# Rational stage of a fused attention, rational-unit and expert kernel: second product turned round, reciprocal in PSUM, square terms from ScalarE

## The chip, the cores and the metric

One core of a Trainium2 chip. The time is the device time of one execution in microseconds (us). The kernel before was run three times: 1206.87, 1207.54 and 1207.93 us, median 1207.54.

## The reference

Three stages in a row: a gated linear attention gives x (3072 tokens x 384); the middle one, the rational stage, passes it through a layer whose activation is a quotient of two polynomials; the last sends each token to one of eight experts.

```python
h = x @ w_in                       # 3072 x 384 by 384 x 2048
P = a[0] + a[1] * h + a[2] * h2 + a[3] * h3
Q = 1.0 + np.abs(b[0]) * np.abs(h) + np.abs(b[1]) * h2
g = P / (Q + 1e-06)
x2 = g @ w_out                     # 2048 x 384
...
do_compute = x2 @ w_skip > 0
e_idx = np.argmax(x2 @ w_gate, axis=1)
```

## The kernel before

The change touches only the rational stage, `_rational_phase`. It goes through 6 groups of 512 tokens, and in each group through 16 units: a unit f is 128 of the 2048 hidden columns. Group 0, the pairs of groups 1 to 4 and group 5 are the same code (`groups`); from group 1 on each group also carries the routing of the group before it, piece by piece in fixed units. The order on each engine is that in which the code is written: every engine has its own loop, and semaphores tie them together. There is no scheduler.

A unit passes these steps (names as in the code, lines as in the profile):

- TensorE (PE): `first_product`, h transposed, nine matmuls of 512 columns into one of two PSUM banks pH (L1597 to L1599). Products are split in a rounded high part and a low rest, so each product is three.
- ScalarE (ACT), `front`: Abs of h (L1378), Identity with scale and bias, a3 h + a2 (L1379), and the linear term of Q (L1382). `back`, one unit behind: Ln (L1388) and Exp (L1390), the reciprocal of Q as exp(-ln Q). `round_g`, two units behind: the cast g_hi (L1396).
- GpSimd (POOL): quad, the product that completes Q - 1 (L1330), and two units behind the rest g_lo (L1322).
- VectorE (DVE), `front`: two Horner steps with h read from pH (L1468, L1469); the second frees pH (`h_used`). `back`, one unit behind: one Newton step on the reciprocal (L1476, L1477) and the last product that gives g (L1478); all its tensors lie in SBUF.
- PE: `second_product`, four units behind (LAG = 4): for each of four blocks of 128 tokens three matmuls, g stationary and w_out moving, 384 columns, into four banks pA (L1610 to L1612).

Routing of the group before: in unit 3 ACT takes the four pA into `rows` (`evacuate`, L1404); in units 5 and 6 PE transposes rows into pX and ACT copies them back as x2T (`copy_rowsT`, L1369); unit 7 PE computes the logits (L1576); unit 8 DVE chooses the expert (`choose`, L1490 to L1506); unit 10 PE counts ranks (L1584 to L1587); unit 11 DVE sets the slots (`settle`, L1514 to L1529); unit 12 POOL scatters the rows, four indirect DMAs (L1312). The next group's x is rounded by ACT (L1364) and split by DVE (L1484) in unit 13. On SP's queue `store` writes rows to the output once they are copied.

Which piece stands behind which is set by the loop bodies. ACT's, in one unit:

```python
front(n, f)
if f >= 1 or route:
    back(*behind(n, f, 1))
if f >= 2 or route:
    round_g(*behind(n, f, 2))
```

and `round_g` begins with `act.wait_ge(g_ready, u + 1 + RT)`, which is met once DVE has written g of that same unit.

## Time and profile before

| | |
|---|---|
| median of the runs | 1207.54 us |
| the profiled execution, span | 1204.7 us |
| first to last matmul of the rational stage's products | 534.1 to 1069.2 us |
| busy over the span: PE, DVE, ACT, POOL | 778.3, 967.7, 641.4, 652.4 us |
| mean granted TensorE clock over the span | 0.872 |

The profile lists one execution. Its time is given as the span, from the first to the last instruction; an execution's own device time also holds what lies around the span. A row of a timeline is start, duration, engine, line, operation, written tile <- read tiles, and in brackets how long the engine stood idle before and what released it. Instructions of one engine overlap a little, so the distance of two starts can be shorter than the first one's duration.

### The profile page before, as it was taken

How to read it: one execution, taken by the hardware profiler on the slowest of the kernel's cores; microseconds unless marked ns; L12 is line 12 of the kernel's file. 1: busy time of each engine (PE TensorE's matmuls, PEld its weight loads, DVE VectorE, ACT ScalarE, POOL GpSimd, SP SyncE). 2: the span in 40 equal slices, each digit the busy share in tenths (PEclk: the TensorE clock that was granted, in tenths of full speed). 3: DMA queues.
4: the chain of work that ended last, by engine and by line, in shares of the span. 5: the costliest groups of instructions: out<-in, count | busy, mean ns of one | idle time of the engine just before them, and what ended most of it. 6: DMA issues, size and time to landing. Idle time of an engine off the chain costs nothing. (4 is left out here: it accounts for less than half of the span.)

```text
span 1204.7 us, 14780 instructions
## 1 busy us (share of the span) xinstructions
PE 778.3 (65%) x4658; PEld 687.0 (57%) x4659; DVE 967.7 (80%) x1110; ACT 641.4 (53%) x912; POOL 652.4 (54%) x580
## 2 busy tenths in 40 slices
PE   0000274637534834938889889879889889852996
PEld 0000254527533833926778769768769769751875
DVE  4759959976787468619999998988999999955873
ACT  4123280327224333628778767667668677642772
POOL 0731846989889703016654554554555555524653
PEclk9999977658766966979999899898999899885999
DMA  6200102222103122420000000000000000046690
GB/s 196 79 7 4 75 4 95 98 50 85 24 17 100 50 52 105 132 67 1 1 27 27 1 27 27 0 28 26 0 26 26 0 1 27 0 152 232 239 331 19
DMA packets 65877, 74.03 MB, mean 61 GB/s; under 512 B 33744, under 2 KB 57808, under 8 KB 63376
## 3 DMA queue, kind: packets, MB, share of 16 engines
q1 hardware_dynamic: 53520, 67.67, 16.8%
q10 hardware_dynamic: 9984, 4.72, 1.6%
q0 software_dynamic: 2304, 0.81, 0.3%
q8 instruction: 31, 0.51, 0.2%
q14 instruction: 38, 0.31, 0.1%
HBM read 61.77 MB, written 17.75 MB: 66 GB/s over the span
## 5 line engine op out<-in xcount | busy, mean ns | idle before, releaser
L1330 POOL TENSOR_TENSOR habs<-lin,habs 128x512 f32<-128x512 f32 x96 | 140.0, 1458 | 114.8 <-ACT lin L1382 114.2
L1322 POOL TENSOR_TENSOR g_lo<-g,g_hi 128x512 fp32r<-128x512 f32 x96 | 128.4, 1338 | 120.9 <-ACT g_hi L1396 120.5
L1597 PE MATMUL pH<-xT_hi,w_in_hi 128*128 128x512 f32 x288 | 126.7, 440 | 66.9 <-DVE g L1469 48.9
L911 PE MATMUL pT<-ident,tilde 128*96 128x128 f32 x192 | 31.9, 316 | 206.4 <-DVE tilde L760 200.1
L1610 PE MATMUL pA<-w_out_hi,g_hi 128*128 128x384 f32 x384 | 135.7, 353 | 15.2 <-ACT rows L1404 11.5
L911 PEld LDWEIGHTS pT<-ident,tilde 128*96 128x96 f32 x192 | 24.4, 147 | 211.0 <-issue 141.8
L1611 PE MATMUL pA<-w_out_lo,g_hi 128*128 128x384 f32 x384 | 133.9, 349 | 0.0
L1612 PE MATMUL pA<-w_out_hi,g_lo 128*128 128x384 f32 x384 | 133.3, 347 | 0.0
L1478 DVE SCALAR_TENSOR_TENSOR g<-g,coef,lin 128x512 f32<-128x512 f32 x96 | 124.0, 1292 | 3.4
L1599 PE MATMUL pH<-xT_hi,w_in_lo 128*128 128x512 f32 x288 | 120.6, 419 | 0.0
L1598 PE MATMUL pH<-xT_lo,w_in_hi 128*128 128x512 f32 x288 | 120.0, 417 | 0.0
L1396 ACT CAST g_hi<-g 128x512 fp32r<-128x512 f32 x96 | 59.1, 616 | 107.3 <-DVE g L1478 107.3
L861 PE MATMUL pS<-qT,kT 96*128 96x128 f32 x384 | 67.5, 335 | 67.2 <-DVE probs L766 60.5
L1597 PEld LDWEIGHTS pH<-xT_hi,w_in_hi 128*128 128x128 f32 x288 | 57.6, 200 | 92.0 <-DVE g L1469 62.8
L1476 DVE SCALAR_TENSOR_TENSOR lin<-habs,inv 128x512 f32<-128x512 f32 x96 | 104.8, 1092 | 5.2 <-ACT inv L1390 5.0
L1477 DVE SCALAR_TENSOR_TENSOR lin<-lin,inv 128x512 f32<-128x512 f32 x96 | 97.7, 1017 | 3.3
L861 PEld LDWEIGHTS pS<-qT,kT 96*128 96x128 f32 x384 | 60.4, 241 | 69.3 <-DVE probs L766 61.7
L1610 PEld LDWEIGHTS pA<-w_out_hi,g_hi 128*128 128x128 f32 x384 | 76.4, 199 | 22.5 <-ACT rows L1404 10.8
L1468 DVE TENSOR_TENSOR g<-g,pH 128x512 f32<-128x512 f32 x96 | 65.2, 679 | 17.9 <-ACT g L1379 17.7
L1611 PEld LDWEIGHTS pA<-w_out_lo,g_hi 128*128 128x128 f32 x384 | 76.1, 198 | 4.4
L1382 ACT ACTIVATE lin<-habs,coef 128x512 f32<-128x512 f32 x96 | 78.1, 813 | 0.0
L1378 ACT ACTIVATE habs<-pH 128x512 f32<-128x512 f32 x96 | 57.1, 595 | 39.3 <-PE pH L1599 34.9
(219 smaller groups left out, 2272.7 us busy)
## 6 DMA issues: line engine op xcount, KB each, us to landing
expert_raw<-in_moe_w_dram SPq DMA_DIRECT2D x16, 1536.0 KB, 8.3
...
```

Of the source, the lines that this page charges most:

```text
L861: last = T.matmul(pS[hh][:, i * P:(i + 1) * P], kTf[:, cols], qTf[:, cols], start=True, stop=True)
L1322: nc.gpsimd.tensor_tensor(g_lo[:, f % RG, :], g[:, f % RG, :], g_hi[:, f % RG, :].bitcast(f32), ALU.subtract).then_inc(g_split, 1)
L1330: nc.gpsimd.tensor_tensor(quad[:, t, :], lin[:, t, :], habs[:, t, :], ALU.mult).then_inc(quad_ready, 1)
L1476: link(V.scalar_tensor_tensor(e, quad[:, t, :], 1.0 + EPS, r, ALU.add, ALU.mult))
L1477: link(V.scalar_tensor_tensor(e, e, 2.0, r, ALU.subtract, ALU.mult))
L1478: V.scalar_tensor_tensor(g[:, f % RG, :], g[:, f % RG, :], coef[:, 0:1], e, ALU.add, ALU.mult).then_inc(g_ready, 1)
L1597: T.matmul(pH[f % 2][:, :], w_in_hi[:, k, fs], xT_hi[:, par, k, :], start=(k == 0), stop=False)
L1598: T.matmul(pH[f % 2][:, :], w_in_hi[:, k, fs], xT_lo[:, par, k, :], start=False, stop=False)
L1599: last = T.matmul(pH[f % 2][:, :], w_in_lo[:, k, fs], xT_hi[:, par, k, :], start=False, stop=(k == KD - 1))
L1610: T.matmul(pA[t][:, 0:DM], g_hi[:, f % RG, ts], w_out_hi[:, f, :], start=(f == 0), stop=False)
L1611: T.matmul(pA[t][:, 0:DM], g_hi[:, f % RG, ts], w_out_lo[:, f, :], start=False, stop=False)
L1612: last = T.matmul(pA[t][:, 0:DM], g_lo[:, f % RG, ts], w_out_hi[:, f, :], start=False, stop=(f == NF - 1))
```

## The change

- The square term of Q comes from ACT: `front` now writes Abs(|b0| h) (L1396 of the new code), Square(root h) (L1397) with root the square root of |b1|, and Identity last (L1399); POOL adds the two. The root is made once, by six small instructions on ACT and DVE.
- Ln writes a buffer of its own (L1405), Exp writes the reciprocal into PSUM, two banks pR (`invert`, L1412).
- DVE's five instructions of a unit stand in a new order (`unit`): scaling of unit u-1 by the reciprocal (L1507), square of unit u (L1511), Newton product of u-1 in pR (L1514), second Horner step of u (L1517), last product of u-1, which gives g (L1520).
- ACT's loop body is now log, round_g, invert, front.
- The second product has w_out stationary and g moving: three blocks of 128 output columns, 512 tokens wide, three banks pA (L1676 to L1678). Its result is already transposed, so ACT (two blocks) and DVE (one) evacuate it straight into x2T, and PE transposes it to rows, one block of 128 tokens in each of units 4 to 7 through the one bank pX (L1631), from which ACT copies rows.
- The logits move to unit 8, the choice of the expert is spread over units 8 and 9, settling over 10 and 11, the scatters over units 12 to 15. On PE the routing now stands between first and second product.

```diff
-        habs = arena("habs", free[1], [RT, GT])
-        lin = sb("lin", [P, RT, GT])
-        quad = habs
-        inv = sb("inv", [P, RT, GT])
-        err = lin
+        quad = arena("quad", free[1], [RT, GT])
+        hsq = sb("hsq", [P, RT, GT])
+        logq = sb("logq", [P, 2, GT])
+        num = sb("num", [P, 2, GT])
...
-        pA = [pb(f"pA{n}") for n in range(TT)]
-        pX = [pb(f"pX{n}") for n in range(2)]
+        pA = [pb(f"pA{n}") for n in range(KD)]
+        pR = [pb(f"pR{n}") for n in range(2)]
+        pX = pb("pX")
...
-        ROUTE_T, ROUTE_LOGITS, ROUTE_PICK, ROUTE_RANK, ROUTE_PLACE, NEXT_X = 5, 7, 8, 10, 11, 13
+        ROUTE_T, ROUTE_LOGITS, ROUTE_PICK, ROUTE_RANK, ROUTE_PLACE, NEXT_X = 4, 8, 8, 10, 11, 13
+        ROUTE_DONE = 2
+        SCATTERS = ((0,), (1,), (2,), (3,))
+        ACT_KS, DVE_KS = (0, 2), (1,)
...
-                    pool.wait_ge(lin_ready, u + 1)
-                    nc.gpsimd.tensor_tensor(quad[:, t, :], lin[:, t, :], habs[:, t, :],
-                                            ALU.mult).then_inc(quad_ready, 1)
+                    pool.wait_ge(terms_ready, u + 1)
+                    nc.gpsimd.tensor_tensor(quad[:, t, :], quad[:, t, :], hsq[:, t, :],
+                                            ALU.add).then_inc(quad_ready, 1)
                     if f >= 2 or route:
                         split(*behind(n, f, 2))
-                    if route and f == ROUTE_PLACE + 1:
-                        scatter(n - 1, 1 - par)
-                    if route and f == NF - 1:
-                        pool.wait_ge(scattered[1 - par], stores_before(n - 1, 1 - par) * TT * 16 + TT * 16)
-                        pool.sem_inc(scatters_done, 1)
+                    if route and f > ROUTE_PLACE:
+                        scatter(n - 1, 1 - par, SCATTERS[f - ROUTE_PLACE - 1])
+                    if route and f == ROUTE_DONE:
+                        landed(n, par)
...
+            act.wait_ge(coef_ready, 2)
+            nc.scalar.activation(root[:, 1:2], root[:, 0:1], ACT.Ln).then_inc(coef_ready, 1)
+            act.wait_ge(coef_ready, 3)
+            nc.scalar.activation(root[:, 1:2], root[:, 1:2], ACT.Exp, scale=0.5).then_inc(coef_ready, 1)
+            act.wait_ge(coef_ready, 7)
...
+            def copy_rows(n, par, t):
+                act.wait_ge(rows_transposed, n * TT + t + 1)
+                if t == 0:
+                    act.wait_ge(out_stored[par], stores_before(n, par) * 16 + 16)
+                    act.wait_ge(scatters_done, n + 1)
+                nc.scalar.copy(rows[:, par, t, 0:DM], pX[:, 0:DM]).then_inc(rows_copied, 1)
 
             def front(n, f):
                 u, t = unit_of(n, f), turn(n, f)
                 act.wait_ge(h_ready, u + 1)
-
-
                 act.wait_ge(g_ready, u + 1)
                 act.wait_ge(g_split, u + 1)
-                nc.scalar.activation(habs[:, t, :], pH[f % 2][:, :], ACT.Abs).then_inc(abs_ready, 1)
+                nc.scalar.activation(quad[:, t, :], pH[f % 2][:, :], ACT.Abs, scale=coef[:, 4:5])
+                nc.scalar.activation(hsq[:, t, :], pH[f % 2][:, :], ACT.Square,
+                                     scale=root[:, 2:3]).then_inc(terms_ready, 1)
                 nc.scalar.activation(g[:, f % RG, :], pH[f % 2][:, :], ACT.Identity,
                                      scale=coef[:, 3:4], bias=coef[:, 2:3]).then_inc(poly_ready, 1)
-                act.wait_ge(abs_ready, u + 1)
-                nc.scalar.activation(lin[:, t, :], habs[:, t, :], ACT.Identity,
-                                     scale=coef[:, 5:6], bias=coef[:, 4:5]).then_inc(lin_ready, 1)
-
-            def back(n, f):
+            def log(n, f):
                 u, t = unit_of(n, f), turn(n, f)
                 act.wait_ge(quad_ready, u + 1)
-                nc.scalar.activation(inv[:, t, :], quad[:, t, :], ACT.Ln, bias=q_one[:, 0:1]).then_inc(act_step, 1)
-                act.wait_ge(act_step, u + 1)
-                nc.scalar.activation(inv[:, t, :], inv[:, t, :], ACT.Exp, scale=-1.0).then_inc(inv_ready, 1)
+                nc.scalar.activation(logq[:, f % 2, :], quad[:, t, :], ACT.Ln, bias=q_one[:, 0:1]).then_inc(log_ready, 1)
+            def invert(n, f):
+                u = unit_of(n, f)
+                act.wait_ge(log_ready, u + 1)
+                act.wait_ge(g_ready, u + RT - 1)
+                nc.scalar.activation(pR[f % 2][:, :], logq[:, f % 2, :], ACT.Exp, scale=-1.0).then_inc(inv_ready, 1)
...
+                act.wait_ge(logits_ready, n + 1)
+                for k in ACT_KS:
+                    nc.scalar.mul(x2T[:, k, :], pA[k][:, :], -1.0).then_inc(x2_act, 1)
...
-                        back(*behind(n, f, 1))
+                        log(*behind(n, f, 1))
                     if f >= 2 or route:
                         round_g(*behind(n, f, 2))
+                    if f >= 1 or route:
+                        invert(*behind(n, f, 1))
+                    front(n, f)
                     if route and f == LAG - 1:
                         evacuate(n - 1, 1 - par)
-                    if route and f == ROUTE_T:
-                        copy_rowsT(n - 1, 1 - par, range(2))
-                    if route and f == ROUTE_T + 1:
-                        copy_rowsT(n - 1, 1 - par, range(2, KD))
+                    if route and ROUTE_T <= f < ROUTE_T + TT:
+                        copy_rows(n - 1, 1 - par, f - ROUTE_T)
...
-            def front(n, f):
-
-                u = unit_of(n, f)
-                dve.wait_ge(poly_ready, u + 1)
-                p = g[:, f % RG, :]
-                link(V.tensor_tensor(p, p, pH[f % 2][:, :], ALU.mult))
-                V.scalar_tensor_tensor(p, p, coef[:, 1:2], pH[f % 2][:, :], ALU.add, ALU.mult).then_inc(h_used, 1)
-
-            def back(n, f):
-
-                u, t = unit_of(n, f), turn(n, f)
-                dve.wait_ge(inv_ready, u + 1)
-                r, e = inv[:, t, :], err[:, t, :]
-                link(V.scalar_tensor_tensor(e, quad[:, t, :], 1.0 + EPS, r, ALU.add, ALU.mult))
-                link(V.scalar_tensor_tensor(e, e, 2.0, r, ALU.subtract, ALU.mult))
-                V.scalar_tensor_tensor(g[:, f % RG, :], g[:, f % RG, :], coef[:, 0:1], e,
-                                       ALU.add, ALU.mult).then_inc(g_ready, 1)
+            def mark(ins):
+                steps[0] += 1
+                ins.then_inc(dve_step, 1)
+                return steps[0]
+            def unit(n, f, ahead, behind_it):
+                if behind_it:
+                    m, e = behind(n, f, 1)
+                    dve.wait_ge(h_used, unit_of(m, e) + 3)
+                    dve.wait_ge(inv_ready, unit_of(m, e) + 1)
+                    r, top_ = pR[e % 2][:, :], num[:, e % 2, :]
+                    scaled = mark(V.scalar_tensor_tensor(top_, g[:, e % RG, :], coef[:, 0:1], r, ALU.add, ALU.mult))
+                if ahead:
+                    dve.wait_ge(poly_ready, unit_of(n, f) + 1)
+                    p = g[:, f % RG, :]
+                    squared = mark(V.tensor_tensor(p, p, pH[f % 2][:, :], ALU.mult))
+                if behind_it:
+                    dve.wait_ge(dve_step, scaled)
+                    product = mark(V.scalar_tensor_tensor(r, quad[:, turn(m, e), :], 1.0 + EPS, r, ALU.add, ALU.mult))
+                if ahead:
+                    dve.wait_ge(dve_step, squared)
+                    V.scalar_tensor_tensor(p, p, coef[:, 1:2], pH[f % 2][:, :], ALU.add, ALU.mult).then_inc(h_used, 1)
+                if behind_it:
+                    dve.wait_ge(dve_step, product)
+                    V.scalar_tensor_tensor(g[:, e % RG, :], r, 2.0, top_, ALU.subtract, ALU.mult).then_inc(g_ready, 1)
+            def evacuate(n):
+                dve.wait_ge(g_used, unit_of(n, NF - 1) + 1 + RG)
+                dve.wait_ge(logits_ready, n + 1)
+                for k in DVE_KS:
+                    V.tensor_scalar(x2T[:, k, :], pA[k][:, :], -1.0, None, ALU.mult).then_inc(x2_dve, 1)
...
+                    unit(n, f, True, f >= 1 or route)
+                    if route and f == LAG - 1:
+                        evacuate(n - 1)
                     if route and f == ROUTE_PICK:
                         choose(n - 1)
+                    if route and f == ROUTE_PICK + 1:
+                        choose_first(n - 1)
+                    if route and f == ROUTE_RANK:
+                        settle(n - 1, 1 - par)
                     if route and f == ROUTE_PLACE:
-                        settle(n - 1, 1 - par)
+                        place_rows(n - 1, 1 - par)
...
+            def transpose_rows(n, t):
+                if t == 0:
+                    pe.wait_ge(x2_act, (n + 1) * len(ACT_KS))
+                    pe.wait_ge(x2_dve, (n + 1) * len(DVE_KS))
+                    pe.wait_ge(rank_used, n + 1)
+                else:
+                    pe.wait_ge(rows_copied, n * TT + t)
+                for k in range(KD):
+                    last = T.transpose(pX[:, k * P:(k + 1) * P], x2T[:, k, t * P:(t + 1) * P], ident[:, :])
+                last.then_inc(rows_transposed, 1)
...
-                for t in range(TT):
+                for k in range(KD):
                     if f == 0 and not (isinstance(n, int) and n == 0):
-                        pe.wait_ge(rows_copied, (n - 1) * TT + (t + 1))
-                    ts = slice(t * P, (t + 1) * P)
-                    T.matmul(pA[t][:, 0:DM], g_hi[:, f % RG, ts], w_out_hi[:, f, :], start=(f == 0), stop=False)
-                    T.matmul(pA[t][:, 0:DM], g_hi[:, f % RG, ts], w_out_lo[:, f, :], start=False, stop=False)
-                    last = T.matmul(pA[t][:, 0:DM], g_lo[:, f % RG, ts], w_out_hi[:, f, :],
+                        if k in ACT_KS:
+                            pe.wait_ge(x2_act, (n - 1) * len(ACT_KS) + (ACT_KS.index(k) + 1))
+                        else:
+                            pe.wait_ge(x2_dve, (n - 1) * len(DVE_KS) + (DVE_KS.index(k) + 1))
+                    ks = slice(k * P, (k + 1) * P)
+                    T.matmul(pA[k][:, :], w_out_hi[:, f, ks], g_hi[:, f % RG, :], start=(f == 0), stop=False)
+                    T.matmul(pA[k][:, :], w_out_hi[:, f, ks], g_lo[:, f % RG, :], start=False, stop=False)
+                    last = T.matmul(pA[k][:, :], w_out_lo[:, f, ks], g_hi[:, f % RG, :],
                                     start=False, stop=(f == NF - 1))
                 last.then_inc(g_used, 1)
...
-                    if f >= LAG or route:
-                        second_product(*behind(n, f, LAG))
-                    if route and f == ROUTE_T:
-                        transpose_rows(n - 1, 1 - par, range(2))
-                    if route and f == ROUTE_T + 1:
-                        transpose_rows(n - 1, 1 - par, range(2, KD))
+                    if route and ROUTE_T <= f < ROUTE_T + TT:
+                        transpose_rows(n - 1, f - ROUTE_T)
                     if route and f == ROUTE_LOGITS:
                         logits(n - 1)
                     if route and f == ROUTE_RANK:
                         ranks(n - 1)
+                    if f >= LAG or route:
+                        second_product(*behind(n, f, LAG))
```

ACT in the third and fourth unit of group 0, first before, then now (habs or quad is Abs, g is Identity, lin the linear term, hsq the square; the row with CAST is `round_g`):

```order
L1378 ACTIVATE habs<-pH 128x512 [waits g_split,g_ready,h_ready]
L1379 ACTIVATE g<-pH,coef 128x512
L1382 ACTIVATE lin<-habs,coef 128x512 [waits abs_ready]
L1388 ACTIVATE inv<-habs,q_one 128x512 [waits quad_ready]
L1390 ACTIVATE inv<-inv 128x512 [waits b_act_step]
L1396 CAST g_hi<-g 128x512 [waits g_used,g_ready]
L1378 ACTIVATE habs<-pH 128x512 [waits g_split,g_ready,h_ready]
```

```order
L1405 ACTIVATE logq<-quad,q_one 128x512 [waits quad_ready]
L1418 CAST g_hi<-g 128x512 [waits g_used,g_ready]
L1412 ACTIVATE pR<-logq 128x512 [waits g_ready,log_ready]
L1396 ACTIVATE quad<-pH,coef 128x512 [waits g_split,g_ready,h_ready]
L1397 ACTIVATE hsq<-pH,root 128x512
L1399 ACTIVATE g<-pH,coef 128x512
```

The cast of unit u-2 stood behind the three activations of unit u; now it stands ahead of them and of the Exp of unit u-1.

DVE in one unit, before and now (the ISA row clears a semaphore at the unit's start):

```order
L1468 TENSOR_TENSOR g<-g,pH 128x512 [waits poly_ready]
L1469 SCALAR_TENSOR_TENSOR g<-g,coef,pH 128x512 [waits b_dve_step]
L1476 SCALAR_TENSOR_TENSOR lin<-habs,inv 128x512 [waits inv_ready]
L1477 SCALAR_TENSOR_TENSOR lin<-lin,inv 128x512 [waits b_dve_step]
L1478 SCALAR_TENSOR_TENSOR g<-g,coef,lin 128x512 [waits b_dve_step]
L1460 ISA
```

```order
L1492 ISA
L1507 SCALAR_TENSOR_TENSOR num<-g,coef,pR 128x512 [waits inv_ready,h_used]
L1511 TENSOR_TENSOR g<-g,pH 128x512 [waits poly_ready]
L1514 SCALAR_TENSOR_TENSOR pR<-quad,pR 128x512 [waits b_dve_step]
L1517 SCALAR_TENSOR_TENSOR g<-g,coef,pH 128x512 [waits b_dve_step]
L1520 SCALAR_TENSOR_TENSOR g<-pR,num 128x512 [waits b_dve_step]
```

The instructions of unit u (L1511, L1517) and of u-1 now alternate, and g of u-1 is still written last.

PE at the ranks of unit 10 in a routing group, before and now (pX is the ranks' bank, pA the second product, pH the first):

```order
L1599 MATMUL pH<-xT_hi,w_in_lo 128x512
L1610 MATMUL pA<-w_out_hi,g_hi 128x384 [waits g_split]
...
L1612 MATMUL pA<-w_out_hi,g_lo 128x384
L1584 MATMUL pX<-onehot,before 128x8 [waits onehot_ready]
```

```order
L1662 MATMUL pH<-xT_hi,w_in_lo 128x512
L1647 MATMUL pX<-onehot,before 128x8 [waits onehot_ready]
L1648 MATMUL pX<-onehot,before 128x24
L1649 MATMUL pX<-onehot_upto,ones 128x24
L1650 MATMUL pX<-onehot_upto,ones 128x8
L1676 MATMUL pA<-g_hi,w_out_hi 128x512 [waits g_split]
```

The ranks, which wait for DVE's choice, moved from behind the second product to ahead of it; the transposes of unit 4 and the logits of unit 8 stand in the same place.

## Rows read from the trace of the kernel before

**Rows 1.** Windows, 700 to 800 us: width, busy PE, PEld, DVE, ACT, POOL, clock.

```profile
700.00:800.00 100.00, 87.39 (x417) 76.06 (x416) 89.79 (x113) 69.59 (x114) 51.59 (x39) 0.93 0.05 17
```

**Rows 2.** Timeline of ACT, one unit of group 0.

```profile
575.86 0.62 ACT L1396 CAST g_hi<-g 128x512 fp32r<-128x512 f32 x1 [1.22 <-DVE g L1478]
576.39 0.59 ACT L1378 ACTIVATE habs<-pH 128x512 f32<-128x512 f32 x1
576.88 0.77 ACT L1379 ACTIVATE g<-pH,coef 128x512 f32<-128x512 f32 x1
...
578.25 0.72 ACT L1388 ACTIVATE inv<-habs,q_one 128x512 f32<-128x512 f32 x1
578.99 0.63 ACT L1390 ACTIVATE inv<-inv 128x512 f32<-128x512 f32 x1
580.85 0.62 ACT L1396 CAST g_hi<-g 128x512 fp32r<-128x512 f32 x1 [1.22 <-DVE g L1478]
```

**Rows 3.** Timeline of DVE, the same unit.

```profile
576.46 0.75 DVE L1469 SCALAR_TENSOR_TENSOR g<-g,coef,pH 128x512 f32<-128x512 f32 x1
577.13 1.26 DVE L1476 SCALAR_TENSOR_TENSOR lin<-habs,inv 128x512 f32<-128x512 f32 x1
578.42 0.69 DVE L1477 SCALAR_TENSOR_TENSOR lin<-lin,inv 128x512 f32<-128x512 f32 x1
579.14 1.67 DVE L1478 SCALAR_TENSOR_TENSOR g<-g,coef,lin 128x512 f32<-128x512 f32 x1
```

**Rows 4.** DVE's five lines of a unit: duration in ns, least/median/most.

```profile
L1468 DVE TENSOR_TENSOR g<-g,pH x96: 672/679/689, 539.3 to 1057.6; 128x512 f32<-128x512 f32 x96
L1469 DVE SCALAR_TENSOR_TENSOR g<-g,coef,pH x96: 746/748/749, 540.0 to 1058.3; 128x512 f32<-128x512 f32 x96
L1476 DVE SCALAR_TENSOR_TENSOR lin<-habs,inv x96: 682/1258/1829, 543.3 to 1061.6; 128x512 f32<-128x512 f32 x96
L1477 DVE SCALAR_TENSOR_TENSOR lin<-lin,inv x96: 691/693/1848, 544.0 to 1062.3; 128x512 f32<-128x512 f32 x96
L1478 DVE SCALAR_TENSOR_TENSOR g<-g,coef,lin x96: 750/752/4458, 544.8 to 1063.1; 128x512 f32<-128x512 f32 x96
```

**Rows 5.** Timeline of DVE: first and last square of the stage, last write of g.

```profile
539.26 0.69 DVE L1468 TENSOR_TENSOR g<-g,pH 128x512 f32<-128x512 f32 x1 [4.09 <-ACT g L1379]
...
1057.55 0.68 DVE L1468 TENSOR_TENSOR g<-g,pH 128x512 f32<-128x512 f32 x1
...
1063.06 1.65 DVE L1478 SCALAR_TENSOR_TENSOR g<-g,coef,lin 128x512 f32<-128x512 f32 x1
```

**Rows 6.** Timeline, the last routing: evacuation, logits, choice, first of four pairs of ranks.

```profile
1069.18 1.64 ACT L1404 ACTIVATE rows<-pA 128x384 f32<-128x384 f32 x4 [3.82 <-PE pA L1612]
...
1073.54 2.85 PE L1576 MATMUL pX<-wg,x2T 128*128 128x9 f32 x24 [0.67 <-ACT x2T L1369]
...
1076.94 0.18 DVE L1496 TENSOR_SCALAR pick<-diff 128x32 f32<-128x32 f32 x1
...
1078.88 0.59 PE L1584 MATMUL pX<-onehot,before 128*128 128x8 f32 x2 [2.49 <-DVE onehot_upto L1506]
```

**Rows 7.** Timeline of PE: start of one first product and of the second product behind it.

```profile
672.02 0.39 PE L1597 MATMUL pH<-xT_hi,w_in_hi 128*128 128x512 f32 x1
...
674.11 0.34 PE L1610 MATMUL pA<-w_out_hi,g_hi 128*128 128x384 f32 x1
```

**Rows 8.** Timeline of PE: a first product after a stop.

```profile
684.86 0.80 PE L1597 MATMUL pH<-xT_hi,w_in_hi 128*128 128x512 f32 x1 [3.92 <-DVE g L1469]
```

**Rows 9.** Windows of 2 us behind that stop; the clock is third from the end.

```profile
688.00:690.00 2.00, 2.00 (x7) 1.79 (x6) 1.93 (x4) 1.84 (x3) 1.68 (x3) 0.50 0.02 0
690.00:692.00 2.00, 2.00 (x11) 2.00 (x10) 2.00 (x1) 1.94 (x4) 2.00 (x2) 0.76 0.02 0
692.00:694.00 2.00, 2.00 (x11) 1.64 (x10) 2.00 (x1) 0.48 (x1) 1.55 (x2) 1.00 0.00 0
```

**Rows 10.** The page's costliest groups: POOL's quad.

```profile
L1330 POOL TENSOR_TENSOR habs<-lin,habs 128x512 f32<-128x512 f32 x96 | 140.0, 1458 | 114.8 <-ACT lin L1382 114.2
```

More of the change, by code:

```diff
@@ L1342, in finish @@
                 split(n, NF - 1)
-                scatter(n, par)
+                scatter(n, par, range(TT))
             plan["prepare"](pool)
+            for n in range(2):
+                pool.dma_start(first_scatter[n:n + 1, :], token[0:1, 0:1]).then_inc(scattered[n], 16)
             pool.sem_inc(g_split, RG)
@@ L1428, in finish @@
             def finish(n, par):
-                back(n, NF - 1)
+                log(n, NF - 1)
                 round_g(n, NF - 2)
+                invert(n, NF - 1)
                 round_g(n, NF - 1)
                 evacuate(n, par)
-                copy_rowsT(n, par, range(KD))
+                for t in range(TT):
+                    copy_rows(n, par, t)
                 exponentials(n)
@@ L1544, in finish @@
             def finish(n, par):
-                back(n, NF - 1)
+                restart()
+                unit(n, NF, False, True)
+                evacuate(n)
                 choose(n)
+                choose_first(n)
                 settle(n, par)
+                place_rows(n, par)
                 plan["make_table"](dve)
@@ L1558, in _, with logits @@
             T = nc.tensor
-            def transpose_rows(n, par, ks):
-                pe.wait_ge(rows_copied, (n + 1) * TT)
-                if not (isinstance(n, int) and n == 0):
-                    pe.wait_ge(diff_ready, n)
-                    pe.wait_ge(rank_used, n)
-                for k in ks:
-                    if k >= 2:
-                        pe.wait_ge(rowsT_copied, n * KD + (k - 1))
-                    for t in range(TT):
-                        last = T.transpose(pX[k % 2][:, t * P:(t + 1) * P], rows[:, par, t, k * P:(k + 1) * P], ident[:, :])
-                    last.then_inc(rows_transposed, 1)
-            def logits(n):
-                pe.wait_ge(rowsT_copied, (n + 1) * KD)
+            def transpose_rows(n, t):
[8 more added lines that the diff above has]
+                last.then_inc(rows_transposed, 1)
+            def logits(n):
+                pe.wait_ge(rows_copied, (n + 1) * TT)
                 for t in range(TT):
                     for k in range(KD):
-                        last = T.matmul(pX[1][:, t * (NE + 1):(t + 1) * (NE + 1)], x2T[:, k, t * P:(t + 1) * P], wg[:, k, :],
+                        last = T.matmul(pX[:, t * (NE + 1):(t + 1) * (NE + 1)], x2T[:, k, t * P:(t + 1) * P], wg[:, k, :],
                                         start=(k == 0), stop=(k == KD - 1))
@@ L1634, in finish @@
                     second_product(n, f)
-                transpose_rows(n, par, range(KD))
+                for t in range(TT):
+                    transpose_rows(n, t)
                 logits(n)
```

58 lines of the change are left out of this document (31 added, 27 removed).

## The prediction

> **What bounds the kernel now.** I read the stretches first, then the timelines of VectorE (DVE) and ScalarE (ACT) over one unit, then the spread of single instructions, then the places where TensorE (PE) stands. In the middle of the rational stage DVE is busy 89.8 of 100 us, PE 87.4, ACT 69.6, POOL 51.6 [rows 1]. A unit without routing takes 4.99 us, from one cast of ACT to the next [rows 2], and each cast has waited 1.22 us for DVE's last write of g. So DVE sets the pace. What fills it is partly not work: two of the three closing instructions take 1.26 and 1.67 us where the one between them takes 0.69 [rows 3]. Over all 96 units the two that read pH from PSUM never stretch (672 to 689 ns, 746 to 749 ns), while the three that read two SBUF tensors reach 1829, 1848 and 4458 ns [rows 4]. What stretches is what reads SBUF twice; I take it for waiting on POOL, which works in SBUF at the same time, though no row here proves the cause.
>
> **The change part by part.** *Reciprocal in PSUM.* All five DVE instructions of a unit now have one SBUF and one PSUM tensor; by [rows 4] none stretches. They take 0.75, 0.68, 0.69, 0.75 and 0.69 us, and overlap 0.08 where nothing is waited for (the 0.75 us one is followed after 0.67 [rows 3]): about 3.2 us a unit in place of 4.99. That alone would free DVE.
>
> *The new order on ACT and DVE* is what I think decides. Before, the cast of unit u-2 stood behind the front of unit u, so DVE's answer to front u-1 had a whole ACT turn to arrive. Now the cast stands ahead of the front of u. It waits for g of u-2, which DVE writes last in its turn u-1, behind two instructions that need the Identity of front u-1. Behind the waiting cast are queued the Exp of u-1 and the three front activations of u; DVE waits for both, PE for the freed pH. This is a ring of one unit: front, DVE, cast, Exp, front. Its length:
> - ACT, from [rows 2]: the cast is followed after 0.53. Exp lasts 0.63 and, overlapping 0.10 like the others, is followed after 0.53. Abs lasts 0.59 with no per-partition operand, Identity 0.77 with two, so 0.09 each; Abs and Square now have one each and are followed after 0.49 + 0.09 = 0.58. Identity 0.77 to its end. Sum 2.99.
> - DVE, from [rows 3, 4]: the square 0.60, the product 0.61, the second Horner step 0.67 to their followers, the last 0.69 to its end. Sum 2.57. The scaling (0.75) runs beside ACT's front, Ln beside DVE: hidden by the ring itself.
> - Two handovers: the last DVE row ends at 580.81, the cast starts at 580.85 [rows 2, 3]; 0.04 each, 0.07 together.
>
> Ring 5.63 us. No row shows ScalarE or DVE writing PSUM. Bounds from the nearest rows: 5.45 if Abs and Square go at Abs's old 0.49, 5.75 if product and last cost like the slow 0.75 us form. I take 5.63, since [rows 4] show no extra for a PSUM input. Here a rule speaks against the change: the Trainium skill (VectorE: DVE Perf Modes, The TRN2 errata) charges a VectorE instruction 58 cycles plus its length from SBUF and 120 plus its length from PSUM, 65 ns more at its 0.96 GHz. By that page, as an estimate, product and last would lengthen the ring by 0.13 and the time by 12 us, to 1256; [rows 4] have 679 ns with a PSUM tensor and 682 without, so the trace does not agree.
>
> From the first square to the last are 95 units, 539.26 to 1057.55, 518.3 us [rows 5]. 95 x 5.63 = 534.9: **+16.6 us**. The old 518.3 contains all routing (5.46 a unit against 4.99 of the quiet one), so routing has to be asked anew.
>
> *Routing on ACT, DVE, POOL and SP* lies in the ring's pauses. ACT waits 2.6 us for DVE, of which Ln takes 0.7; two evacuations or one row copy (0.5 each, four rows took 1.64 [rows 6]) fit. DVE has, between its last and the next scaling that must be over when the Identity ends, some 2.4 us; the evacuated third (0.7), the choice (1.9, below), settling and placing (about 0.2 an instruction) fit one at a time. POOL needs some 2.8 us a unit and one scatter beside it. The stores on SP's queue go out four units later, behind nothing that is due. All zero; were the pauses not there, ACT's six small passes a group (about 3 us, 15 in all) would show.
>
> *Routing on PE* does not fit everywhere. Count from the end of Identity u. pH comes free at 2.0, the first product of u+2 takes 2.1 [rows 7], h is there at 4.2 and needed when Abs of u+2 starts, one ring after Abs of u+1 (0.03 + 2.57 + 0.04 + 0.53 + 0.53 = 3.7), at 9.3: a reserve of 5.1. But three slots now stand between first and second product and make PE wait. (a) Unit 4, the first transposes: for DVE's evacuation, until 3.3; transposes 0.5, second product 2.1 (12 x 384 columns became 9 x 512, the same 4608), first product 2.2: h at 8.1, reserve 1.2. (b) Unit 8: the copied rows are there at 0.5, logits 2.9 [rows 6]: h at 7.8, reserve 1.5. (c) Unit 10: the choice begins at 2.6 and takes 1.9 (pick 1076.94 to ranks 1078.88), ranks, four pairs like the first with 0.59, 0.9 to 2.0 by the clock [rows 6]: h at 9.7 to 10.8, late by 0.4 to 1.5. PE stands 4.7, 1.9 and 5.9 us there. After a stop of 3.92 us in this trace [rows 8] the granted clock was 0.50, the level of 1.2 GHz, and 1.00 again some 6 us after PE restarted [rows 9]; half of that, 3.1 us of work, is lost. With it (a) is late by 1.9, (b) by 1.6, (c) by 3.5. So a group pays 0.4 (clock stays up) to 7; I take the middle, 3.7, since the stops of (a) and (c) are longer than the row's but (b) is not. Five groups: **+18 us** (2 to 35).
>
> *Ends.* Six small steps make the root of the coefficient before the first rounding, each like the small DVE row of 0.18 [rows 6] with a handover, 1.4 in all, and the front's third activation comes 0.7 later: **+2.1**. From the last square to the last g was 1063.06 + 1.65 - 1057.55 = 7.2 us [rows 5]; now cast, Exp, scaling, product and last in a row, 5.9: -1.3. The last routing copies and transposes four rows one after another through one bank, some 5.6 us against 4.36 (1069.18 to 1073.54 [rows 6]): +1.2. Together 0.
>
> Sum 16.6 + 18 + 2.1 = 36.7 on a span of 1204.7: 1241.4. The runs' median, 1207.54, lies 2.8 above that span, so **1244 us**. With the bounds of ring and stalls together: 1211 to 1272.
>
> **Rivals.** *Faster: the ring does not bind.* If the cast finds g written when its turn comes, ACT and DVE run beside each other. Then the next ring sets the pace: Square, POOL's sum (1.46 by its old mean [rows 10]), Ln, cast, Exp, Abs, Square: 0.68 + 1.46 + 0.62 + 0.53 + 0.53 + 0.58 and handovers of 0.1, 4.5 us, above PE's 4.2. 95 x 4.5 = 428, 91 less than 518.3; with the ends and the same stalls 1137 us. For it: DVE's 3.2, ACT's 3.7 and PE's 4.2 are all under 4.5. Against it: the cast reaches its turn about 1.4 us after Identity (once Ln has started on POOL's sum), DVE's four instructions need 2.6; it turns only if they take under 1.4, and [rows 4] has none of the four under 0.67.
>
> *No change.* The ring at or just under its lower bound, 5.40, and a clock that stays up: 513 + 2, so 1207 us. For it: after several shorter pauses PE's clock stays high in [rows 1] (0.93 mean). Against it: the pointer price is plain in [rows 2].
>
> *The change does not free DVE.* If POOL still holds instructions with one PSUM input, product or last stretches once a unit by 0.6 (1.26 against 0.69 [rows 3]): ring 6.2, 57 us more, 1300 us. Against it stand all 192 pH readers of [rows 4].
>
> **How the numbers follow.** A measurement of this kernel tells about 0.2%, 2.4 us, from no change. Forecast 0.81, all of it slower; PSUM still held 0.04, slower; no change 0.06, of which 0.05 within the bound and 0.01 slower; the ring not binding 0.09, faster. Faster 0.09, same 0.05, slower 0.86. The range drops the faster rival and the thin ends: the forecast without its outer bounds, 1214 to 1264.
>
> **What would show it.** Right: DVE's five instructions all under 0.8 us; DVE busy near 60% in the stage; ACT's cast waiting 1.2 us or more for DVE in nearly every unit, and DVE's square waiting for Identity; quiet units, the whole first group among them, at 5.6 us where they were 4.99; PE standing at the first transposes and the ranks with half clock behind them. Wrong: units near 4.5 with PE or POOL as the releaser (the faster rival), DVE instructions over 1 us (held), or a quiet unit of 5.6 with no stall in routing groups (then only the stall term falls, and the time is near 1227).

## The result and the profile after

The changed kernel takes 1235.11 us, median of 4 runs (1234.47 to 1245.43), beside 1207.37 us for the kernel before in the same comparison: ratio 1.0254, 95% interval 1.0216 to 1.0291. It is slower by 2.5%. The profiled execution has a span of 1234.0 us, 29.3 more than before.

The window of 700 to 800 us after, columns as in [rows 1]:

```profile
700.00:800.00 100.00, 86.05 (x372) 67.55 (x371) 64.88 (x115) 70.39 (x115) 51.11 (x42) 0.97 0.05 16
```

DVE, which filled 89.8 us of [rows 1], now works 64.9; PE, ACT and POOL are where they were, and no engine is full. So a chain of waits sets the pace. DVE's lines of a unit, durations in ns, least/median/most, against [rows 4]:

```profile
L1507 DVE SCALAR_TENSOR_TENSOR num<-g,coef,pR x96: 741/747/750, 543.7 to 1089.0; 128x512 f32<-128x512 f32 x96
L1514 DVE SCALAR_TENSOR_TENSOR pR<-quad,pR x96: 687/689/697, 546.2 to 1089.8; 128x512 f32<-128x512 f32 x96
L1520 DVE SCALAR_TENSOR_TENSOR g<-pR,num x96: 683/684/691, 547.5 to 1090.5; 128x512 f32<-128x512 f32 x96
```

Nothing stretches any more: the last product, 4458 ns at its worst before, stays within 8 ns. The reciprocal in PSUM did free DVE. Now one unit of ACT in the same group as [rows 2]:

```profile
564.98 0.62 ACT L1418 CAST g_hi<-g 128x512 fp32r<-128x512 f32 x1 [1.15 <-DVE g L1520]
565.50 0.59 ACT L1412 ACTIVATE pR<-logq 128x512 f32<-128x512 f32 x1
566.04 0.67 ACT L1396 ACTIVATE quad<-pH,coef 128x512 f32<-128x512 f32 x1
566.61 0.68 ACT L1397 ACTIVATE hsq<-pH,root 128x512 f32<-128x512 f32 x1
567.18 0.77 ACT L1399 ACTIVATE g<-pH,coef 128x512 f32<-128x512 f32 x1
568.69 0.72 ACT L1405 ACTIVATE logq<-quad,q_one 128x512 f32<-128x512 f32 x1 [0.74 <-POOL quad L1335]
570.57 0.62 ACT L1418 CAST g_hi<-g 128x512 fp32r<-128x512 f32 x1 [1.15 <-DVE g L1520]
```

And DVE in that unit:

```profile
566.20 0.75 DVE L1507 SCALAR_TENSOR_TENSOR num<-g,coef,pR 128x512 f32<-128x512 f32 x1 [1.26 <-ACT pR L1412]
567.99 0.69 DVE L1511 TENSOR_TENSOR g<-g,pH 128x512 f32<-128x512 f32 x1 [1.04 <-ACT g L1399]
568.59 0.69 DVE L1514 SCALAR_TENSOR_TENSOR pR<-quad,pR 128x512 f32<-128x512 f32 x1
569.19 0.74 DVE L1517 SCALAR_TENSOR_TENSOR g<-g,coef,pH 128x512 f32<-128x512 f32 x1
569.85 0.68 DVE L1520 SCALAR_TENSOR_TENSOR g<-pR,num 128x512 f32<-128x512 f32 x1
```

Read the two together, from start to start: cast 0.52, Exp 0.54, Abs 0.57, Square 0.57, Identity until DVE's square 0.81, then 0.60, 0.60, 0.66, and from the last product to the next cast 0.72. That is 5.59 us, and it closes on itself: ACT stands for DVE (1.15 at the cast) and DVE for ACT (1.04 at the square) in the same unit. Each stands while the other works.

The stage has three parts. Its first and last square, against [rows 5]:

```profile
541.57 0.69 DVE L1511 TENSOR_TENSOR g<-g,pH 128x512 f32<-128x512 f32 x1 [4.77 <-ACT g L1399]
...
1085.18 0.69 DVE L1511 TENSOR_TENSOR g<-g,pH 128x512 f32<-128x512 f32 x1 [1.03 <-ACT g L1399]
```

They lie 543.6 us apart, 25.3 more than before. The start came 2.3 later (539.26), and from the last square to the end of the span it is 148.8 us where it was 147.15, 1.7 more: 25.3 + 2.3 + 1.7 = 29.3. Of the 543.6, 95 units of 5.585 (the quiet distance, from the first group to the last) are 530.6. The other 13.0 are what the longer units add, 14.4, less 1.6 by which the stage's first distance (3.94) is shorter; the rest is rounding. Nearly all of the longer units carry routing; one stands at the edge of the loop over groups.

### The profile page after: what moved, and what is told of

The parts are those of the page before. It is cut to its first block and busy times, and to the rows that moved or that the text cites. A ratio compares the mean times of both kernels' runs of the same rounds, so it can differ in the third digit from the quotient of the medians.

```text
span 1234.0 us, 14431 instructions
## 1 busy us (share of the span) xinstructions
PE 788.1 (64%) x4370; PEld 654.9 (53%) x4371; DVE 818.0 (66%) x1120; ACT 635.6 (52%) x908; POOL 624.3 (51%) x582
## 5 line engine op out<-in xcount | busy, mean ns | idle before, releaser
L1335 POOL TENSOR_TENSOR quad<-quad,hsq 128x512 f32<-128x512 f32 x96 | 123.5, 1286 | 296.4 <-ACT hsq L1397 281.2
L1511 DVE TENSOR_TENSOR g<-g,pH 128x512 f32<-128x512 f32 x96 | 66.1, 688 | 108.5 <-ACT g L1399 108.5
L1507 DVE SCALAR_TENSOR_TENSOR num<-g,coef,pR 128x512 f32<-128x512 f32 x96 | 71.7, 747 | 97.5 <-ACT pR L1412 92.2
L1676 PE MATMUL pA<-g_hi,w_out_hi 128*128 128x512 f32 x288 | 122.8, 426 | 4.4 <-POOL g_lo L1327 4.3
L1677 PE MATMUL pA<-g_lo,w_out_hi 128*128 128x512 f32 x288 | 119.9, 416 | 0.0
L1678 PE MATMUL pA<-g_hi,w_out_lo 128*128 128x512 f32 x288 | 119.8, 416 | 0.0
L1405 ACT ACTIVATE logq<-quad,q_one 128x512 f32<-128x512 f32 x96 | 69.7, 726 | 54.9 <-POOL quad L1335 54.9
L861 PEld LDWEIGHTS pS<-qT,kT 96*128 96x128 f32 x384 | 64.9, 256 | 60.4 <-DVE probs L766 52.8
L1399 ACT ACTIVATE g<-pH,coef 128x512 f32<-128x512 f32 x96 | 74.5, 776 | 0.0
L1396 ACT ACTIVATE quad<-pH,coef 128x512 f32<-128x512 f32 x96 | 64.6, 673 | 15.0 <-PE pH L1662 14.9
L1517 DVE SCALAR_TENSOR_TENSOR g<-g,coef,pH 128x512 f32<-128x512 f32 x96 | 71.2, 742 | 0.0
L1676 PEld LDWEIGHTS pA<-g_hi,w_out_hi 128*128 128x128 f32 x288 | 57.9, 201 | 18.4 <-POOL g_lo L1327 6.1
```

Of the source, the lines that this page charges most:

```text
L861: last = T.matmul(pS[hh][:, i * P:(i + 1) * P], kTf[:, cols], qTf[:, cols], start=True, stop=True)
L1335: nc.gpsimd.tensor_tensor(quad[:, t, :], quad[:, t, :], hsq[:, t, :], ALU.add).then_inc(quad_ready, 1)
L1399: nc.scalar.activation(g[:, f % RG, :], pH[f % 2][:, :], ACT.Identity, scale=coef[:, 3:4], bias=coef[:, 2:3]).then_inc(poly_ready, 1)
L1507: scaled = mark(V.scalar_tensor_tensor(top_, g[:, e % RG, :], coef[:, 0:1], r, ALU.add, ALU.mult))
L1517: V.scalar_tensor_tensor(p, p, coef[:, 1:2], pH[f % 2][:, :], ALU.add, ALU.mult).then_inc(h_used, 1)
L1676: T.matmul(pA[k][:, :], w_out_hi[:, f, ks], g_hi[:, f % RG, :], start=(f == 0), stop=False)
```

## The experiments

| kernel | median us | to before | quiet unit us | stage, first to last square, us |
|---|---|---|---|---|
| before | 1207.6 | 1 | 4.99 | 518.3 |
| the change | 1235.1 | 1.025 | 5.585 | 543.6 |
| e1, cast behind the front | 1163.5 | 0.964 | 3.96 | 473.1 |
| e2, Exp ahead of the cast | 1200.9 | 0.994 | 5.065 | 507.0 |
| e3, PE's routing behind the second product | 1227.4 | 1.016 | 5.58 | 532.6 |
| e5, kernel before with the cast ahead | 1350.8 | 1.119 | 6.91 | 658.4 |
| e4, e1 with the reciprocal in SBUF | 1216.2 | 1.008 | 4.08 | 515.3 |
| e6, e1 and e3 together | 1139.2 | 0.943 | 3.96 | 441.1 |
| e7, e6 with later ranks | 1138.2 | 0.943 | 3.95 | 442.4 |
| e8, e7 with the logits spread | 1136.2 | 0.941 | 3.96 | 440.1 |

The kernel before was run again beside the experiments, hence its 1207.6. The quiet unit is the median distance of two squares in the first group. The stages come from the profiled execution of each.

**e1: the cast back behind the front.** The theory is the ring of 5.6 us through the cast; the rival is the handover of the reciprocal through PSUM, or ACT as a whole.

```diff
                     if f >= 1 or route:
                         log(*behind(n, f, 1))
-                    if f >= 2 or route:
-                        round_g(*behind(n, f, 2))
                     if f >= 1 or route:
                         invert(*behind(n, f, 1))
                     front(n, f)
+                    if f >= 2 or route:
+                        round_g(*behind(n, f, 2))
```

> Edit: in the changed kernel, ACT's loop body has the cast of unit u-2 behind the front of unit u again; nothing else moves. Theory (a ring of one unit runs through the cast that stands ahead of the front): the ring is gone. The quiet unit falls from 5.58 us to what comes next, PE's 18 matmuls of 512 columns (about 4.2 us) or the ring Square, POOL's sum, Ln, Exp, Abs, Square (about 4.0 us); the cast's wait on DVE, 106.5 us in all between 530 and 1080, falls under 20. Time 1235 less 95 x 1.4 = 1102, plus up to 10 us a group for PE waits on routing that the ring covers now: 1100 to 1160. Rival A (the pace is set by the handover of the reciprocal through PSUM between ACT and DVE, the order of the cast does not matter): 1230 to 1240. Rival B (ACT as a whole is too slow, its six activations and the cast): 1235 as well, with ACT busy over 95%.

1163.52 us (1161.37 to 1168.13), ratio 0.9639 [0.9595, 0.9683]. One line moved takes 71.6 us off the changed kernel. The waits of ACT from 530 to 1080 us (tile and line waited with, releaser: us in all, times, longest), e1:

```profile
ACT quad L1396 <- PE pH L1662: 83.5, 32, 8.8
...
ACT logq L1405 <- POOL quad L1335: 14.7, 60, 0.7
...
ACT g_hi L1418 <- DVE g L1520: 5.7, 3, 2.3
```

and the changed kernel:

```profile
ACT g_hi L1418 <- DVE g L1520: 106.5, 93, 3.2
ACT logq L1405 <- POOL quad L1335: 53.5, 84, 0.7
ACT quad L1396 <- PE pH L1662: 14.9, 9, 3.8
```

The cast's wait is gone, and what ACT waits for now is PE's h. In the first group PE has no gap left (e1, 560 to 620 us, columns as in [rows 1]):

```profile
560.00:620.00 60.00, 60.00 (x262) 48.88 (x260) 48.86 (x76) 56.21 (x92) 38.09 (x30) 1.00 0.05 14
```

The unit is 3.96 us, a little under the 4.0 to 4.2 of the theory; the time is 3.5 us above its range, since units 9 to 11 of a routing group now take 8.4, 7.2 and 9.8 us. Both rivals fall: the handover is as it was, and ACT, which the ring kept at 70.4 of 100 us, could do 56.2 of 60.

**e2: Exp ahead of the cast.** The cast stays ahead of the front; only Exp leaves the ring. This asks whether the sum of the ring is right, not only its place.

```diff
-                    if f >= 2 or route:
-                        round_g(*behind(n, f, 2))
                     if f >= 1 or route:
                         invert(*behind(n, f, 1))
+                    if f >= 2 or route:
+                        round_g(*behind(n, f, 2))
                     front(n, f)
```

> Edit: in the changed kernel, Exp of unit u-1 goes ahead of the cast of u-2 (order Ln, Exp, cast, front); the cast still stands ahead of the front. Theory (ring): only Exp's step of 0.53 us leaves the ring, since Exp now runs while DVE still works on g; the quiet unit is 5.585 - 0.53 = 5.05 us, and the time 1235 - 95 x 0.53 = 1185 (1178 to 1195, for stalls of routing that a shorter unit covers less). Rival A (handover of the reciprocal): an earlier Exp means an earlier scaling, the unit falls by more than 0.53 or, if the PSUM bank is not free sooner, not at all: 1235. Rival C (the ring runs through Exp and not through the cast): the cast's wait on DVE falls away, and the unit is near 4.2 us: under 1150.

1200.85 us (1197.98 to 1204.43, 10 runs), ratio 0.994 [0.9921, 0.996]. ACT in the first group of e2:

```profile
570.84 0.62 ACT L1418 CAST g_hi<-g 128x512 fp32r<-128x512 f32 x1 [0.52 <-DVE g L1520]
...
574.80 0.60 ACT L1412 ACTIVATE pR<-logq 128x512 f32<-128x512 f32 x1
575.90 0.62 ACT L1418 CAST g_hi<-g 128x512 fp32r<-128x512 f32 x1 [0.51 <-DVE g L1520]
```

The unit is 5.06 us where 5.05 was worked out: the ring is what it was added up to be. The time misses its range by 6 us, and the reason is in the other term: 95 x 5.065 = 481.2, so 25.8 of the stage's 507.0 us lie above the quiet distance, nearly all in routing groups, twice the 13.0 of the changed kernel. A shorter ring covers less. I had said so and allowed 10 us at most.

**e3: PE's routing behind the second product.** The changed kernel, its ring untouched.

```diff
+                    if f >= LAG or route:
+                        second_product(*behind(n, f, LAG))
                     if route and ROUTE_T <= f < ROUTE_T + TT:
                         transpose_rows(n - 1, f - ROUTE_T)
...
-                    if f >= LAG or route:
-                        second_product(*behind(n, f, LAG))
```

> Edit: in the changed kernel, PE's transposes, logits and ranks stand behind the second product of their unit instead of between first and second product. Theory (PE's stops at the first transposes and the ranks cost about 11 us over five groups, since PE waits there with the second product and the next first product queued behind): PE does the second product while DVE works; the intervals of units 5 and 11 fall to the quiet 5.585 us, the time by 8 to 13 us: 1222 to 1227. The quiet unit stays 5.58. Rival (the long intervals come from ACT's and DVE's own routing work, not from PE): 1233 to 1237.

1227.35 us (1226.85 to 1227.82), ratio 1.0164 [1.0128, 1.0201]: 7.8 us less than the changed kernel, just past the small end of what was expected (8 to 13). Of the units 5 and 11 in five groups only two are still clearly longer than the quiet one (6.41 and 6.53), the quiet unit is 5.58, and 95 of them leave some 2 us of the stage, counted as above, instead of 13.0. In the profiled executions the stage is 11.0 us shorter, but began 3.7 later (545.27), so what the whole time shows is less.

**e5: the kernel before, with the cast ahead.** All the rest as before: DVE's old order, all in SBUF.

```diff
-                    front(n, f)
                     if f >= 1 or route:
                         back(*behind(n, f, 1))
                     if f >= 2 or route:
                         round_g(*behind(n, f, 2))
+                    front(n, f)
```

> Edit: in the kernel before, ACT's loop body becomes Ln and Exp of u-1, cast of u-2, front of u, as in the changed kernel; nothing else moves. Theory (the position of the cast alone makes a ring): cast .53, Abs .49, Identity .77, square .60, Horner .67, then DVE's three closing instructions, 2.0 us where nothing is held and 3.7 as in the quiet unit of before, and 0.08 of handovers: 5.1 to 6.8 us a unit in place of 4.99, so 1207 + 95 x 0.1 to 1.8: 1217 to 1380, likeliest near 6.0 us and 1300. Rival (the position of the cast costs nothing by itself; the reciprocal in PSUM or the alternating order on DVE is what slowed the changed kernel): 1200 to 1212.

1350.81 us (1350.1 to 1351.81), ratio 1.1191 [1.115, 1.1231]. So the place of the cast makes the ring by itself. One of its units, first DVE, then ACT:

```profile
570.67 0.69 DVE L1468 TENSOR_TENSOR g<-g,pH 128x512 f32<-128x512 f32 x1 [1.85 <-ACT g L1379]
571.39 0.75 DVE L1469 SCALAR_TENSOR_TENSOR g<-g,coef,pH 128x512 f32<-128x512 f32 x1
572.06 1.17 DVE L1476 SCALAR_TENSOR_TENSOR lin<-habs,inv 128x512 f32<-128x512 f32 x1
573.26 1.67 DVE L1477 SCALAR_TENSOR_TENSOR lin<-lin,inv 128x512 f32<-128x512 f32 x1
574.97 0.75 DVE L1478 SCALAR_TENSOR_TENSOR g<-g,coef,lin 128x512 f32<-128x512 f32 x1
577.57 0.69 DVE L1468 TENSOR_TENSOR g<-g,pH 128x512 f32<-128x512 f32 x1 [1.85 <-ACT g L1379]
```

```profile
575.75 0.62 ACT L1396 CAST g_hi<-g 128x512 fp32r<-128x512 f32 x1 [1.65 <-DVE g L1478]
576.28 0.59 ACT L1378 ACTIVATE habs<-pH 128x512 f32<-128x512 f32 x1
576.77 0.77 ACT L1379 ACTIVATE g<-pH,coef 128x512 f32<-128x512 f32 x1
```

From start to start, DVE's five take 0.72, 0.67, 1.20, 1.71 and, to the cast, 0.78; the cast takes 0.53, Abs 0.49, Identity until the next square 0.80. Together that is the distance of 6.90 us, and again each engine names the other as what it waited for. It is just past the upper end of 5.1 to 6.8: two of the closing three are long, as before (1.17 and 1.67 us), and now stand in the ring.

**e4: e1 with the reciprocal in SBUF.** Exp writes over its logarithm; the rest is e1.

```diff
-        pR = [pb(f"pR{n}") for n in range(2)]
+        pR = [logq[:, n, :] for n in range(2)]
...
                 act.wait_ge(quad_ready, u + 1)
+                act.wait_ge(g_ready, u + RT - 1)
```

> Edit: the kernel of the first experiment (cast behind the front), with the reciprocal written by Exp over its logarithm in SBUF instead of into PSUM; Ln waits for the g that read the buffer before. Theory (the three DVE instructions that read two SBUF tensors stretch as in the kernel before, to 1.26 and 1.67 us; the PSUM bank is what frees DVE): with the ring gone DVE sets the pace again, the quiet unit goes from 3.96 to about 5.0 us and the time from 1163.5 to 1200 to 1240. Rival (DVE's stretching in the kernel before had another cause, such as the two linked instructions on one buffer; the PSUM bank adds nothing): DVE's instructions stay under 0.8 us, the unit at 3.96, the time at 1158 to 1170.

1216.18 us (1208.39 to 1220.16), ratio 1.0075 [1.0048, 1.0101]: 52.7 us more than e1. Durations of e4 in ns, the last product and POOL's rest g_lo (DVE's lines stand one lower there):

```profile
L1521 DVE SCALAR_TENSOR_TENSOR g<-logq,num x96: 676/1126/2179, 549.0 to 1065.0; 128x512 f32<-128x512 f32 x96
...
L1327 POOL TENSOR_TENSOR g_lo<-g,g_hi x96: 1255/1748/1852, 551.7 to 1066.4; 128x512 fp32r<-128x512 f32 x96
```

and g_lo in e1:

```profile
L1327 POOL TENSOR_TENSOR g_lo<-g,g_hi x96: 1263/1296/1316, 550.2 to 1021.6; 128x512 fp32r<-128x512 f32 x96
```

With a second SBUF input the last product goes from 681 ns (its median in e1) to 1126, and POOL's instruction beside it from 1296 to 1748. The prediction had taken this from [rows 4] without proof; this pair of runs shows it, and so do the single rows of e4. The 23 last products that no POOL instruction overlaps take 0.68 or 0.69 us, the other 73 a median of 1.13; the 12 g_lo that overlap none of DVE's three with two SBUF inputs take 1.26 to 1.29, the other 84 a median of 1.75. So each holds the other up. Ln's added wait is not what costs: ACT's waits in e4 have none of Ln for DVE. The Trainium skill (SBUF — State Buffer, Who interferes with whom) says that a VectorE instruction with two SBUF inputs contends with a GpSimd instruction that reads SBUF, and one with at most one SBUF input, outside the modes that use two ports, doesn't; e1 and e4 agree on both halves. In the first group the unit grew only to 4.08, not to the 5.0 that I expected; later quiet units take 4.6 to 4.9. How much is held would depend on which instructions meet; that was not taken further.

**e6, e7, e8: PE's slots without the ring.** e6 is e1 and e3 together. e7 puts ranks and settling a unit later. e8 takes the logits apart.

```diff
-        ROUTE_T, ROUTE_LOGITS, ROUTE_PICK, ROUTE_RANK, ROUTE_PLACE, NEXT_X = 4, 8, 8, 10, 11, 13
+        ROUTE_T, ROUTE_LOGITS, ROUTE_PICK, ROUTE_RANK, ROUTE_PLACE, NEXT_X = 4, 8, 8, 11, 12, 13
...
-        SCATTERS = ((0,), (1,), (2,), (3,))
+        SCATTERS = ((0,), (1,), (2, 3))
```

e8, in `transpose_rows`, in place of `logits`; `choose` reads these columns once the last row is copied:

```diff
+                for k in range(KD):
+                    last = T.matmul(pX[:, DM + t * (NE + 1):DM + (t + 1) * (NE + 1)], x2T[:, k, t * P:(t + 1) * P],
+                                    wg[:, k, :], start=(k == 0), stop=(k == KD - 1))
+                if t == TT - 1:
+                    last.then_inc(logits_ready, 1)
```

> Edit: both single edits together, cast behind the front and PE's routing behind the second product. Theory (without the ring PE is the limit, and each of its stops counts in full; in the first experiment units 9 to 11 take 8.4, 7.2 and 9.8 us, of which PE stands 4.4 us for the choice): the second product, 2.1 us, fills part of that stop, 2 to 6 us a group with the clock that it loses: 1133 to 1153. Rival (the long units are the routing's own work on PE and the clock behind it, not the order): 1158 to 1166. Adding the two single gains, 71.6 and 7.8 us from 1235.1, gives 1156.

> Edit: as the one before, and PE's ranks and DVE's settling one unit later (unit 11, placing in 12, the four scatters over units 13 to 15). Theory: when PE comes to the ranks, DVE has had one unit more for the choice and PE no longer stands; with 16 units of PE's 4.15 us and 2.7 us of logits, 2 of ranks and 2 of transposes a routing group takes 71 to 76 us where it took 81 to 83 in the first experiment: 1105 to 1135. Rival (the clock, which falls behind the 24 small matmuls of the logits as well, keeps units 9 to 12 long): within 6 us of the kernel with both edits.

> Edit: as the one before, and the 24 small matmuls of the logits are no longer one block of 2.74 us in unit 8, but six ahead of the transposes in each of units 4 to 7, in other columns of the same bank. In the first experiment the granted clock fell from 1.00 to 0.50 behind that block, though PE had not stood still, and nine matmuls took 0.43 us each in place of 0.23. Theory (the block of small matmuls itself brings the clock down): spread, the clock stays at 1.00 in units 8 and 9, and each routing group gets 1.5 to 2.5 us shorter, 7 to 13 us in all against the one before. Rival (the clock falls for another reason, such as the time since the last fall): no change beyond 3 us.

e6: 1139.21 us, ratio 0.9433 [0.9403, 0.9463]. It is 17 below the 1156 of the two single gains: what PE loses in its slots was partly covered by the ring, and counts in full without it. e7: 1138.24 us, 0.9428 [0.9395, 0.9461], no different from e6, as the rival had it, and 3 us above the range of the theory. The clock, which the rival gave as the reason, is not: granted clock 1.00 over the 79 units behind the first group (e6: 0.98), so also in the busy part of its first routing group, with PE's records full (e7, columns as in [rows 1]):

```profile
642.00:646.00 4.00, 4.00 (x32) 3.72 (x31) 2.56 (x5) 3.12 (x6) 2.52 (x2) 1.00 0.25 84
646.00:650.00 4.00, 4.00 (x19) 3.26 (x19) 1.20 (x4) 1.79 (x3) 0.45 (x1) 1.00 0.00 0
```

The stop at the ranks did go, but another came in its place. PE's waits from 605 to 990 us, first e6, then e7 (us in all, times, longest):

```profile
PE pX L1647 <- DVE onehot_upto L1557: 9.7, 5, 2.3
PE pA L1676 <- DVE x2T L1527: 2.1, 5, 0.5
PE pH L1660 <- DVE g L1517: 1.7, 1, 1.7
```

```profile
PE pH L1660 <- DVE g L1517: 13.1, 15, 2.0
PE pA L1676 <- DVE x2T L1527: 4.3, 5, 1.2
```

In e7 it is the first product that waits, three times a group, until DVE has freed pH. The 79 units take 377.9 us, 76.5 for 16, just over the 71 to 76 that I had added up; PE is busy for 360.4 of them, and its waits for DVE, 17.4 us, are the rest. e8: 1136.21 us, 0.9413 [0.9382, 0.9444], 2.0 below e7 with single runs that overlap, not the 7 to 13 that the theory wanted. The theory presumed that the clock falls behind the logits; in e7 it did so in one group of five, so there was little to win. e6 to e8 are all some 6% faster than the kernel before and 8% faster than the change.

## Why the prediction came out as it did

Forecast 1244 us, measured 1235.1, slower with 0.86, for the cause that was named. Its steps:

- *DVE is freed*: right. No row over 750 ns, against 4458 before, and e4 shows what the bank is worth once the ring is gone: 52.7 us.
- *The ring*: right, and sized at 5.63 where it is 5.585. No step is off by more than 0.01: those of the cast, Abs, Square, the product and the second Horner step are shorter by that, Exp's is longer. So +12.3 us, not +16.6. e1 takes the ring away, e2 shortens it by one step and gets that step, e5 makes it in the other kernel.
- *The price of PSUM*: product and last take 689 and 684 ns with PSUM on one or both sides, [rows 4] 682 at the least with none. The extra that the Trainium skill (VectorE: DVE Perf Modes, The TRN2 errata) puts on a PSUM source, 62 cycles or by estimate 65 ns, is in no row here either.
- *Stalls on PE*: +13.0 where +18 was said, from the places that were named but for one. Slot (a) stood 4.5 us in each group, as worked out (4.7), and cost 1.3 and 1.1 us in two groups and 0.15 to 0.3 in three, at half clock (1.9 was said). Slot (b) cost nothing, though the clock fell behind it in three groups, for which 1.6 had been counted. Slot (c) cost 3.7 us in two groups, 0.55 in three; the loop's edge behind the third group, not foreseen, 2.1. The term that was mis-sized is the stop of PE at (b) and (c): each was counted as if PE came there with all earlier work done. At (b) it stood 0.15 us at the most, not 1.9; at (c) 5.9 us were counted, and the rows have 3.92 or 2.35. In the first group with routing PE worked on from the logits, without a stop, until 681.6; the ranks themselves came when they had been counted, 4.4 us behind the end of the Identity (4.5). PE after, and ACT's Abs of the unit behind:

```profile
670.35 2.85 PE L1639 MATMUL pX<-wg,x2T 128*128 128x9 f32 x24 [0.15 <-ACT rows L1388]
...
685.53 0.39 PE L1647 MATMUL pX<-onehot,before 128*128 128x8 f32 x2 [3.92 <-DVE onehot_upto L1557]
...
778.95 0.39 PE L1647 MATMUL pX<-onehot,before 128*128 128x8 f32 x2 [2.35 <-DVE onehot_upto L1557]
```

```profile
694.07 0.69 ACT L1396 ACTIVATE quad<-pH,coef 128x512 f32<-128x512 f32 x1 [3.65 <-PE pH L1662]
...
784.31 0.69 ACT L1396 ACTIVATE quad<-pH,coef 128x512 f32<-128x512 f32 x1 [0.47 <-PE pH L1662]
```

Behind the stop of 3.92 the clock went to half, behind that of 2.35 it did not (two windows of 2 us, the third number from the end):

```profile
688.00:690.00 2.00, 2.00 (x6) 1.56 (x5) 1.71 (x6) 0.82 (x3) 0.61 (x1) 0.50 0.00 0
```

```profile
780.00:782.00 2.00, 2.00 (x10) 1.63 (x10) 1.86 (x3) 0.83 (x2) 2.00 (x2) 1.00 0.00 0
```

So the middle that I took between "clock stays up" and "clock falls" was two cases: the two groups with a stop of 3.9 us lost 3.7, the three with 2.28 to 2.36 lost 0.55. Those three are the groups in which the clock had already been down behind the logits, two units earlier (0.50 or 0.55 in their windows); PE came later to the ranks there, and stood less. For (c) alone the working had given 3.5 with the fall and 0.4 without it, close to both cases; that the middle of all slots also came near the total is in part luck, since (b) cost nothing and the loop's edge came in.

- *Ends*: the start +2.3 for +2.1. The finish was put at 0 and is +1.7. From the last square to the first evacuation 1.1 us are gained, as said, and the four copies in a row cost 2.0 (1.2 said). But the last logits ran at half clock:

```profile
1101.99 5.29 PE L1639 MATMUL pX<-wg,x2T 128*128 128x9 f32 x24 [0.57 <-ACT rows L1388]
```

5.29 us at a granted clock of 0.50 against 2.85 at 1.00 in [rows 6]; just ahead of them PE had stood four times, 0.57 us each, for a copied row. By difference, 1.6 us come back in the stage behind.

- *The faster rival*, 1137 us if the ring did not bind: wrong for this kernel, with 0.09. Taking the ring away gave 1163.5, and 1139 with the routing behind the second product. Its own bound, 4.5 us a unit through POOL, does not hold for e1: POOL's sum takes 1.29 us there, not 1.46, and the cast, 0.53 of the bound, has left that ring too. The 3.8 that are left lie under what PE takes, which was put at 4.2 and is 3.96.

## What to carry to other kernels

When an instruction moves ahead in an in-order engine, ask what it waits for and who makes that: if the maker waits for something queued behind the moved instruction, the two engines no longer overlap, and the sum of one turn of both is the new pace. A change may do what it was made for (DVE's load fell by more than a quarter) and lose it all to one line of order; so try the line by itself. And when a chain goes, cost the stalls anew that it had covered: here they came to 13 us under a ring of 5.6 and to 26 under one of 5.1.

## What had not been expected

The granted clock fell to half behind the 24 small matmuls of the logits (9 columns each, 2.74 us) also where PE had not stood ahead of them: it was busy for 17.96 (e1) and 18.00 (e7) of the 18 us before the blocks shown here. First e1 behind the block of 639.47 us, then e7 behind its last one (949.72):

```profile
644.00:646.00 2.00, 2.00 (x6) 1.60 (x5) 1.28 (x5) 0.00 (x0) 0.00 (x0) 0.50 0.01 4
```

```profile
953.72:955.72 2.00, 2.00 (x6) 1.52 (x6) 0.00 (x0) 0.00 (x0) 0.00 (x0) 0.50 0.00 0
```

It fell behind all five such blocks in e1, behind one of five in e6 and in e7, behind three of five in the changed kernel and in e3, and behind none in e2. What decides it stays open; e8, which was to settle it, had too few falls to compare with. Exp into PSUM takes 595 ns (median of 96) where Exp into SBUF took 630 [rows 2].
